# Attention in units of one query tile of both heads, with values stationary on column halves

### What does this kernel compute?

```python
scores = scale * np.matmul(q, k.transpose(0, 1, 3, 2))
thresh = np.max(scores, axis=-1, keepdims=True) - tau
scores = np.where(scores >= thresh, scores, -1000000000.0)
scores = scores - np.max(scores, axis=-1, keepdims=True)
attn = np.exp(scores)
attn = attn / (np.sum(attn, axis=-1, keepdims=True) + 1e-09)
attn_out = np.matmul(attn, v)                     # then to rows x of (B, S, H * D)
logits = np.einsum('bsd,de->bse', x, w_gate)      # and x @ w_local, for the routing
...
```

### What does the change do?

- The tiles are ordered by unit: query tile j of head 0, then of head 1, and MIX last. A unit's probabilities of both heads lie in one pT buffer of nine chunks.
- The value product holds the values (128 keys x 64 columns) as weights and moves the probabilities. Head 0 goes to output partitions 0 to 63, head 1 to 64 to 127, in turn, so one unit's output is transposed: 128 rows of head and value column, by query. ScalarE copies it to SBUF without scaling.
- One more matmul (rows_back) with that output as weights and [identity, w_gate, w_local] of each head side by side as moving operand gives rows and logits together. VectorE scales them by the inverse sums into x_pair, and GpSimd adds the logits up.
- The maximum becomes a tensor_scalar that also writes the negated scores to SBUF (s_neg, three buffers); exponential and mask read them there. A score bank is thus free after its maximum, the scores run two tiles ahead, and VectorE takes the maximum of tile i+1 before the mask of tile i.
- The row sums' addition of the small constant moves from VectorE to GpSimd. Rows are stored by three transfers a pair in place of two.

The last pair's tail end, semaphores and constants are left out of this cut.

```diff
-        v_tail = sb(att, "v_tail", [P, 2, 2, 2 * DH])
...
-        pT = sb(att, "pT", [P, 2, NJ, P])
+        s_neg = sb(att, "s_neg", [P, 3, S])
+        pT = sb(att, "pT", [P, 2, 2 * NJ - 1, P])
...
-        x_pair = sb(route, "x_pair", [P, 2, NJ, P])
-        xTr = sb(route, "xTr", [P, NJ * P])
+        id_wg = sb(route, "id_wg", [P, PPB, 2, XW])
+        x_pair = sb(route, "x_pair", [P, 2, NJ, 2, XW])
...
+        v_tail = sb(prob_rows, "v_tail", [P, 2, 2 * DH])
...
-        PLACE = {0: 0, 1: 1, 3: 0, 4: 1}
-        SHARED = [(0, 1), (2, 3), (MIX,), (MIX + 1, MIX + 2), (MIX + 3, MIX + 4)]
-
-        def role(i):
-
-            u = [i in unit for unit in SHARED].index(True)
-            return u, SHARED[u], len(SHARED[u]) == 2, i == SHARED[u][-1]
+        def place(i):
+
+            if i == MIX:
+                return NU - 1, None, NJ - 1, True
+            return i // 2, i % 2, i // 2, i % 2 == 1
 
         def p_of(i):
 
-            u, unit, two, _ = role(i)
-            at = (i - unit[0]) * NJ * P
-            return p_two[:, PLACE[u], at:at + S] if two else p_mix[:, 0:S]
+            u, head, _, _ = place(i)
+            return p_mix[:, 0:S] if head is None else p_two[:, u % 2, head * NJ * P:head * NJ * P + S]
+
+        def m_of(i, par):
+            return par * NM + i
...
-                sp.wait_ge(s_norm, (hp + 1) * NT)
+                sp.wait_ge(s_x, (hp + 1) * NU)
                 rows = x_dram.rearrange("(b s) w -> b s w", b=B)[bass.ds(hp // PPB, 1), :, bass.ds((hp % PPB) * P, P)]
-                sp.dma_start(rows[:, 0:BODY, :].rearrange("o (j p) w -> p (o j) w", p=P),
-                             x_pair[:, par, 0:NJ - 1, :]).then_inc(s_xst[par], 16)
-                sp.dma_start(rows[:, BODY:S, :].rearrange("o p w -> p o w"),
-                             x_pair[0:TAIL, par, NJ - 1:NJ, :]).then_inc(s_xst[par], 16)
+                for h in range(2):
+                    sp.dma_start(rows[:, 0:BODY, h * DH:(h + 1) * DH].rearrange("o (j p) w -> p (o j) w", p=P),
+                                 x_pair[:, par, 0:NJ - 1, h, 0:DH]).then_inc(s_xst[par], 16)
+                sp.dma_start(rows[:, BODY:S, :].rearrange("o p (h w) -> p (o h) w", w=DH),
+                             x_pair[0:TAIL, par, NJ - 1, :, 0:DH]).then_inc(s_xst[par], 16)
...
+            sp.wait_ge(s_idwg, 1)
+            for h, rows in enumerate((A_ROWS, B_ROWS)):
+                for w, cols in ((w_gate, slice(DH, DH + E)), (w_local, slice(DH + E, XW))):
+                    sp.dma_start(id_wg[rows, :, h, cols], w.rearrange("(c h p) e -> h p c e", h=2, p=DH)[h]
+                                 ).then_inc(s_small, 16)
...
+            def sums(hp, i, par):
+
+                m = m_of(i, par)
+                first = m if i == MIX else m - 1
+                pool.tensor_scalar(rsum[:, first:m + 1], rowsum[:, first:m + 1], EPS_SUM, None, ALU.add).then_inc(s_sum, 1)
+
+            def add_logits(hp, par):
+
+                pool.wait_ge(s_x, (hp + 1) * NU)
+                rows = lg[:, bass.ds((hp // PPB) * NJ, NJ), :]
+                for h in range(2):
+                    pool.wait_ge(s_lg, hp * 2 + h + 1)
+                    pool.tensor_tensor(pool_ready[:, :], one[:, :], one[:, :], ALU.mult)
+                    pool.tensor_tensor(rows, rows, x_pair[:, par, :, h, DH:XW], ALU.add).then_inc(s_lg, 1)
...
-                ge(pe, s_prob, n - 1)
+                ge(pe, s_negm, n - 1)
...
-            def pv_tile(hp, i, par):
-
-                n = hp * NT + i
-                pe.wait_ge(s_pt, n + 1)
-                u, unit, two, ends = role(i)
-                ge(pe, s_norm, n - (i - unit[0]))
-                if i == 0:
+            def value_product(hp, u, par, out):
+
+                last = MIX if u == NU - 1 else 2 * u + 1
+                pe.wait_ge(s_pt, hp * NT + last + 1)
+                if out is pvo:
+                    ge(pe, s_x, hp * NU + u)
+                if u == 0:
                     pe.wait_ge(s_v[par], (hp // 2 + 1) * 64)
...
+                weights = pT[:, (par + u) % 2, :, :]
+                cols = [slice(0, TAIL), slice(TAIL, P)] if u == NU - 1 else [slice(0, P)] * 2
+                block = [NJ - 1, NJ - 1] if u == NU - 1 else [0, NJ - 1]
+                for c in range(NJ):
+                    for h, rows in enumerate((A_ROWS, B_ROWS)):
+                        o = out[rows, 0:cols[h].stop - cols[h].start]
+                        if c < NJ - 1:
+                            mm = pe.matmul(o, v_raw[:, par, c, h, :], weights[:, block[h] + c, cols[h]],
+                                           start=(c == 0), stop=False)
+                        else:
+                            mm = pe.matmul(o, v_tail[:, par, h * DH:(h + 1) * DH], weights[:, 2 * NJ - 2, cols[h]],
+                                           start=False, stop=True)
                 mm.then_inc(s_pv, 1)
 
-            def tail_transposed(hp, par):
...
-            def columns_transposed(hp, par):
...
-            def logits(hp):
...
+            def rows_back(hp, u, o, out):
+
+                pe.wait_ge(s_o, hp * NU + u + 1)
+                pe.matmul(out, o, id_wg[:, bass.ds(hp % PPB, 1), :, :].rearrange("p k h w -> p (k h w)"),
+                          start=True, stop=True).then_inc(s_back, 1)
...
+            score_tile(0, 1, 0)
...
-                    if has_tiles and i < NT - 1:
-                        score_tile(hp, i + 1, par)
-                    elif has_prep and i == NT - 1:
-                        score_tile(hp + 1, 0, 1 - par)
-                    if has_prev if i < 1 else has_tiles:
+                    if has_prev and i == 3:
+                        rows_back(hp - 1, NU - 1, o_sb[:, 0, :], pvo[:, X_COLS])
+                    if i + 2 < NT:
+                        score_tile(hp, i + 2, par)
+                    elif has_prep:
+                        score_tile(hp + 1, i + 2 - NT, 1 - par)
+                    if has_prev or i > 0:
                         transpose_tile(*back(hp, i, par, 1))
-                    if has_prev if i < 2 else has_tiles:
-                        pv_tile(*back(hp, i, par, 2))
+                    if has_prev and i == 1:
+                        rows_back(hp - 1, NU - 2, o_sb[:, 0, :], pvo[:, X_COLS])
+                    if i in (4, 6, 8):
+                        if not has_prev and i == 4:
+                            pe.wait_ge(s_small, 80)
+                        rows_back(hp, i // 2 - 2, o_sb[:, 0, :], pvo[:, X_COLS])
+                    if has_prev and i == 0:
+                        value_product(hp - 1, NU - 2, 1 - par, pvo)
+                    if has_prev and i == 2:
+                        value_product(hp - 1, NU - 1, 1 - par, pvo)
+                    if i in (3, 5, 7):
+                        value_product(hp, (i - 3) // 2, par, pvo)
...
             def exp_tile(hp, i, par):
-                n, m = hp * NT + i, par * NT + i
+                n, m = hp * NT + i, m_of(i, par)
                 act.wait_ge(s_negm, n + 1)
-                act.activation(e_sb[:, (par + i) % 2, :].rearrange("p (a c) -> p a c", a=2),
-                               scores[:, (par + i) % 2, :, 0:HALF], ACT.Exp, bias=negm[:, m:m + 1]).then_inc(s_exp, 1)
+                ge(act, s_prob, n - 1)
+                act.activation(e_sb[:, (par + i) % 2, :], s_neg[:, i % 3, :], ACT.Exp, bias=negm[:, m:m + 1],
+                               scale=-1.0).then_inc(s_exp, 1)
 
             def take_transposes(hp, i, par):
-                chunks = NJ if role(i)[3] else NJ - 1
+                u, head, _, ends = place(i)
                 act.wait_ge(s_tp, hp * NT + i + 1)
-                act.copy(pT[:, (par + i) % 2, 0:chunks, :],
-                         weights_out[:, 0:chunks * P].rearrange("p (c q) -> p c q", q=P)).then_inc(s_pt, 1)
-
-            def normalise(hp, last, par):
...
+                to = pT[:, (par + u) % 2, NJ - 1:, :] if ends else pT[:, (par + u) % 2, 0:NJ - 1, :]
+                act.copy(to, weights_out[:, 0:(NJ if ends else NJ - 1) * P].rearrange("p (c q) -> p c q", q=P)).then_inc(s_pt, 1)
+
+            def take_product(hp, u, at, out):
+
+                g, wide = hp * NU + u, TAIL if u == NU - 1 else P
+                act.wait_ge(s_pv, g + 1)
+                act.copy(o_sb[:, at, 0:wide], out[:, 0:wide]).then_inc(s_o, 1)
...
+                for i in range(NT):
-                    if has_prev if i < 1 else has_tiles:
+                    if has_prev and i == 1:
+                        take_product(hp - 1, NU - 2, 0, pvo)
+                    if has_prev and i == 3:
+                        take_product(hp - 1, NU - 1, 0, pvo)
+                    if i in (4, 6, 8):
+                        take_product(hp, i // 2 - 2, 0, pvo)
+                    if i < NT - 1:
+                        exp_tile(hp, i + 1, par)
+                    elif has_prep:
+                        exp_tile(hp + 1, 0, 1 - par)
+                    if has_prev or i > 0:
```

(182 more changed lines are left out.)

167 lines of the change are left out of this document (51 added, 116 removed).

### What did one profiled run look like?

One profiled execution on the slowest core, in us unless ns is written; L12 is line 12 of the kernel. 1 busy time (PEld: TensorE's weight loads), 2 busy tenths in 40 slices (PEclk: granted clock), 3 DMA queues, 4 the chain that ended last, 5 costly groups with the idle time before them and its releaser, 6 DMA issues.

```text
span 1148.1 us, 20283 instructions
## 1 busy us (share of the span) xinstructions
PE 1094.5 (95%) x6658; PEld 987.0 (86%) x6659; DVE 519.1 (45%) x1188; ACT 407.2 (35%) x821; POOL 362.8 (32%) x413
## 2 busy tenths in 40 slices
PE   6999999999999769999999999999999999999996
PEld 5899999999999648888888888898989989898995
DVE  6878888788787652232232233440312213031110
ACT  5767776777777601111111112420201102021110
POOL 1233333211111066698689992201101010010000
PEclk9999999999999869999999999999999999999999
DMA  8222332223225058745536634100101010010000
GB/s 232 65 54 61 74 74 53 53 73 75 63 53 179 22 165 314 226 158 198 183 115 221 231 99 148 45 3 21 35 19 38 10 46 0 18 37 9 19 1 28
DMA packets 104065, 100.88 MB, mean 88 GB/s; under 512 B 65056, under 2 KB 74272, under 8 KB 103520
## 3 DMA queue, kind: packets, MB, share of 16 engines
q1 hardware_dynamic: 91040, 71.54, 20.5%
q0 software_dynamic: 4880, 16.00, 4.5%
q10 hardware_dynamic: 8112, 12.89, 3.6%
HBM read 73.95 MB, written 22.03 MB: 84 GB/s over the span
## 4 chain that ended last, share of the span: by engine, by line
PE 66%; issue 22%; POOL 6%; DVE 2%; POOLq 1%; ACT 0%; DVEq 0%
PE scores L963 6%; PE scores L965 6%; PE scores L964 6%; PE scores L877 4%; PE scores L879 4%; PE ptr L877 4%; PE scores L878 4%; PE ptr L879 4%; PE ptr L878 4%; PE bankx L877 3%; PE pvo L877 3%; PE bankx L879 3%; PE pvo L879 3%; PE pvo L878 3%; PE bankx L878 3%
## 5 line engine op out<-in xcount | busy, mean ns | idle before, releaser
L724 PE MATMUL pvo<-v_raw,pT 128*128 128x64 f32 (+1 forms) x1152 | 149.9, 273 | 14.4 <-ACT x_pair L1024 12.5
L724 PEld LDWEIGHTS pvo<-v_raw,pT 128*128 128x128 f32 x1152 | 139.8, 191 | 25.9 <-issue 24.6
L1171 ACT ACTIVATE hTc<-scores 128x384 fp32r<-128x384 f32 x96 | 46.8, 492 | 253.3 <-PE scores L965 248.2
L1208 DVE SCALAR_TENSOR_TENSOR p_two<-scores,thr,e_sb 128x576 f32<-128x576 f32 x128 | 104.6, 817 | 69.9 <-ACT e_sb L1000 69.0
L1000 ACT ACTIVATE e_sb<-scores,negm 128x576 f32<-128x576 f32 x144 | 107.0, 743 | 69.0 <-DVE negm L1199 67.3
L664 POOL DMA_INDIRECT out<-xm x18 | 17.7, 984 | 356.4 <-DVE xm L1503 356.4
L963 PE MATMUL scores<-xnT,w_hl 128*128 128x384 f32 x384 | 129.2, 336 | 0.0
L964 PE MATMUL scores<-xnT,w_hl 128*128 128x384 f32 x384 | 129.1, 336 | 0.0
L965 PE MATMUL scores<-xnT,w_hl 128*128 128x384 f32 x384 | 129.1, 336 | 0.0
L594 POOL TENSOR_TENSOR w_hl<-w_raw,w_hl 128x4096 fp32r<-128x4096 f32 x14 | 126.7, 9052 | 1.1
L514 POOL TENSOR_TENSOR thr<-neg_tau,negm 128x1 f32<-128x1 f32 x144 | 27.6, 192 | 295.9 <-DVE negm L1199 295.9
(11 more groups left out here) (228 smaller groups left out, 2220.3 us busy)
## 6 DMA issues: line engine op xcount, KB each, us to landing
w_raw<-in_moe_w SPq DMA_DIRECT2D x16, 2048.0 KB, 9.2
w_raw<-in_moe_w_ch SPq DMA_DIRECT2D x4, 2048.0 KB, 9.0
y_sorted<-y_sb ACTq DMA_DIRECT2D x25, 256.5 KB, 3.5
x_sorted<-ring SPq DMA_DIRECT2D x23, 256.0 KB, 5.7
xg<-x_sorted ACTq DMA_DIRECT2D x23, 256.0 KB, 6.1
q1T<-q1T SPq DMA_DIRECT2D x30, 144.0 KB, 2.4
q_raw<-in_q SPq DMA_DIRECT2D x32, 128.0 KB, 2.4
v_raw<-in_v SPq DMA_DIRECT2D x32, 128.0 KB, 2.4
```

What stands on the lines that cost most here:

```text
L724: mm = pe.matmul(out, pT[:, (par + i) % 2, c, :], v_raw[:, par, c, heads, :].rearrange("p h d -> p (h d)"), start=(c == 0 and i == unit[0] ...
L1208: dve.scalar_tensor_tensor(p_of(i).rearrange("p (a c) -> p a c", **two), scores[:, (par + i) % 2, :, 0:HALF], thr[:, m:m + 1], e_sb[:, (pa ...
```

### What were the times without the change?

| what | value |
|---|---|
| time, median of 3 runs (lowest to highest) | 1150.41 us (1149.66 to 1150.93) |
| the profiled execution's own time | 1149.84 us |
| its span | 1148.1 us |
| TensorE matmuls busy | 1094.5 us, 95% |
| weight loads busy (overlap the matmuls) | 987.0 us, 86% |
| VectorE, ScalarE, GpSimd busy | 519.1, 407.2, 362.8 us |
| mean granted TensorE clock, share of full speed | 0.986 |

### What was expected?

TensorE was to fall by 5 us to about 17.5 us a pair, leaving VectorE to bind: 19.2 us of work plus 1.3 of waits, 20.5 us a pair, saving 46 us over 16 pairs: 1105 us, range 1080 to 1152.

### What happened to the run time?

Run time went up by 2.3%.

The kernel became slower: 1178.08 us median (1174.76 to 1179.81) against 1150.67 us of the runs of before beside it, a ratio of 1.0232 with a 95% interval of 1.0205 to 1.0259. The profiled execution took 1177.51 us, with a span of 1175.7 us. VectorE adds the last routing logits from 394.07 us on before and from 421.70 us on after, and what follows takes as long as it did: the whole loss lies in the attention.

The account below looks back on a forecast made before the run.

Parts of the forecast that it names:

- VectorE as the new limit: Attention stage: once TensorE falls to about 17.5 us a pair, VectorE binds, at 20.5 us a pair including waits.
- the last term of VectorE's sum: Attention, VectorE: 1.3 us a pair kept for waits that remain, added to 19.2 us of work.
- VectorE's sum: Attention, VectorE's work per pair: 18.7 us, less 1.7, plus 0.7 for accumulator reads and 1.5 for scaled row blocks: 19.2 us.
- TensorE's part: Attention, TensorE: value product from about 10.2 to 6.0 us a pair, routing and transposes from 2.0 to 1.2 us.
- The way to a slower kernel that I named: Value product on TensorE: halves run in turn at 0.12 us a pass, 12 us a pair, ending near 1166 us; slower: 0.17.
- The total of 17.5 us a pair: Attention, TensorE's work per pair after the change: about 22.5 us before, less 5 us.
- The masks' waits for the exponential: Attention, VectorE: waits of 44.1 us in ten pairs, said to mostly vanish as the next maximum stands before the mask.
- 46 us that I forecast: Attention: the saving over 16 pairs at 20.5 us a pair.

### Why was the prediction wrong?

The forecast was 1105 us, from a lighter TensorE, with VectorE as the new limit at 20.5 us a pair of heads; measured were 1178.08 us.

**The main cause of the slowdown** is the place of two copies in ScalarE's in-order list. The new product has to pass from TensorE to ScalarE (a copy to SBUF), back to TensorE (rows and logits by one matmul) and to VectorE (scaling). For the last two units of each pair ScalarE had that copy behind the key or query copies for the next pair, and VectorE had the scaling where the next mask or maximum stands behind it. VectorE waited 51.8 us in 232 us for the matmul that gives the rows, 5.7 us a pair, 31.2 us of it for these two units, and a pair took 25.5 us in place of 23.5. Moving just these two copies ahead of the key and query copies took the kernel from 1178.1 to 1152.3 us, 25.8 of the 27.4 us lost, and the wait for these two units to 11.9 us in 230.

**The step that failed** is the last term of VectorE's sum, "1.3 us a pair for waits that remain", and with it the claim that VectorE's work sets the pace. The term was not worked out from the lists. In the kernel after VectorE was busy 131.10 of 175 us, 19.1 us a pair of 25.5, so all its idle time was 6.4 us; the waits for the rows alone were 5.7. I costed each operation that was added, and did not follow the new chain of three hand-overs through the order of each engine's list.

**TensorE's part nearly held in the product.** The prediction had 100 passes a pair with half-width weights cost 50 of the old ones, 6.0 us. They ran at 0.85 us for sixteen, against 0.97 for eight. With the gaps, mostly of 0.17 us, where TensorE changes between half and whole columns, for which the sum had nothing, the product took 1.41 us for a unit of two tiles and 0.91 for the mixed tile's, about 6.5 us a pair. The way to a slower kernel that I named, halves one after the other at the old price, did not happen; the slowdown came from elsewhere. The total of 17.5 us a pair was too small: with the two copies moved, and a transfer that is told of below started sooner, TensorE is busy 210.04 of 230 us at 21.6 us a pair, 19.7 us. That is 2.2 us more, of which the product accounts for about 0.5; where the rest lies is open.

**VectorE's sum was about right.** 19.2 us a pair were forecast. In that same repaired kernel it is busy 199.61 of 230 us, 18.7 us a pair. So TensorE, with 19.7, is still the busier of the two, and VectorE as the new limit is not borne out. The masks' waits for the exponential did vanish (44.1 to 1.2 us).

**Where the expected gain went.** With the copies moved, the kernel only drew level with before, since a second wait stood behind the first. The scores now run two tiles ahead, so the first scores of a pair need that pair's copied queries a step sooner, while the transfer that copies them stood behind six loads and started 2.3 us late (16.3 us of TensorE waiting in 230; with the copies not yet moved it was 4.2). Starting it ahead of the three key loads, besides the moved copies, gave 1122.35 us, 0.975 of before; that start alone, without the moved copies, was not run. So a gain of 28 of the 46 us that I forecast was in the change, and the list positions of two copies and one transfer hid it and cost 27 us more.

**Rivals.** Keeping TensorE busy through its waits brought its granted clock from 0.92 and 0.94 in two stretches of the attention to 0.98 and 1.00 and left the time at 1177.4 us, so the lower clock was mainly a companion of the loss; the idle matmuls held up other work a little (TensorE's wait for the next pair's queries rose from 4.2 to 13.2 us), so the clock may hold a small share of it. Putting the scores ahead of the matmul that gives the rows on TensorE gave 1174.2 us and left VectorE's wait for the rows at 50.2 us: the order of TensorE's list was not it either. Nor were slower operations on VectorE: maximum and mask took 749 and 820 ns, against 750 and 818. What keeps the repaired kernel at 21.6 us a pair and not at 20.5 is open: VectorE still waits 25.6 us in 230 for the rows, and taking those of the first three units a step later left rows and scores together at 28.4 us of waiting and the time at 1122.3 us.

### What carries over to other kernels?

When a change adds a hand-over between engines with in-order lists, write down for each step what stands ahead of the consumer on its list, and what that entry itself waits for; the cost of an operation says nothing about this. A small copy that two other engines wait for goes ahead of long preparation work that nobody needs yet. When work is moved a step earlier, look at everything it reads, transfers in a queue too: an operand that was always in time becomes the next wait, and one repair may only uncover it.

### What did the runs show of the hardware?

GpSimd's threshold, an operation of one column, took 192 ns on average before (150 to 350 us) and 568 ns after (150 to 382 us). Two timelines of the kernel after, of GpSimd and of VectorE, show a long one:

```profile
211.24 0.70 POOL L515 TENSOR_TENSOR thr<-tau_sb,negm 128x1 f32<-128x1 f32 x1 [0.94 <-DVE s_neg L1166]
```

```profile
211.07 0.81 DVE L1175 SCALAR_TENSOR_TENSOR p_two<-s_neg,thr,e_sb 128x576 f32<-128x576 f32 x1
```

It ends at 211.94 us, just behind the mask, which ends at 211.88 and now reads two tensors from SBUF where it read the scores from PSUM before. So it was with 56 of the 82 thresholds: they began while a mask ran and ended 0.04 to 0.06 us behind it. The 11 that began while no mask ran took 0.19 us. The Trainium skill, page "SBUF — State Buffer", section "SBUF: two separate sides", says that of a VectorE operation with two SBUF inputs and a GpSimd operation that reads SBUF the one that starts first shuts the other out for its whole length; these 67 agree. The other 15 took 0.19 us although they stand 0.04 to 0.05 us behind the start of a mask, as here:

```profile
201.32 0.84 DVE L1175 SCALAR_TENSOR_TENSOR p_two<-s_neg,thr,e_sb 128x576 f32<-128x576 f32 x1
```

```profile
201.36 0.19 POOL L515 TENSOR_TENSOR thr<-tau_sb,negm 128x1 f32<-128x1 f32 x1 [2.58 <-DVE s_neg L1166]
```

They would agree only if the threshold had been first, and the records do not show that. In the kernel before none of 76 thresholds began while a mask ran, so no run here tells the mask's new operand from the new order of the two operations. The longer thresholds cost nothing visible: in the kernel after, the masks of single heads' tiles waited 1.2 us in 232 us in all, and in the kernel of 1122 us, faster than before, the threshold still took 536 ns.

In the kernel after TensorE's granted clock was 0.50, its level of 1.2 GHz, from 204.38 to 207.50 us, after 2.70 us in which TensorE had worked for 0.06 us; behind a wait of 2.57 us in the next pair, up to 229.43 us, it stayed at 1.00, the level of 2.4 GHz.
